# Layer 2's chunk pairs in two phases, with the second product as seven block products

### Which function is being tuned?

```python
def _moe2_ref(x, w_in, w_out):          # x 4608x512, w_in 512x2048, w_out 2048x512
    h = x @ w_in
    beta = 1.0
    neg = h <= -beta
    pos = h >= beta
    g = np.where(pos, h, np.where(neg, 0.0, (h + beta) ** 2 / (4.0 * beta)))
    return (g @ w_out).astype(np.float32)
```

### Which lines change?

A pair now runs in two phases. The first makes all eight steps of the first product and leaves the sixteen nonlinear tiles of each of the two chunks in SBUF. The second phase makes the second product, too, by the Strassen-Winograd scheme: seven block products (`block_product`), each over half of the hidden features, 512 tokens and 256 output columns, so that a matmul moves 256 columns and not 512. Per pair that is 7 x 4 x 24 = 672 matmuls of 256 columns in place of 2 x 16 x 12 = 384 of 512 columns. GpSimd makes the sums of nonlinear tiles (`s3`, `s2`, `s1`, `s4`), ScalarE and VectorE split them into a ring of three buffers (`ring_high`, `ring_low`), two tiles at a time, and they add up the output blocks from PSUM. The sums of `w_out` are made once, split, and stored in DRAM while the plain chunk is computed (`split_wo`, `sum_wo`), and `load_ops2` reads them for each block product. The splits of the next pair's inputs are made in the last three block products, 1024 columns at a time.

```diff
-    PRODUCTS = [(0, 0), (4, 2), (1, 3), (5, 5), (2, 4), (3, 1), (6, 6)]
...
+    ORDER1 = [1, 2, 6, 4, 7, 5]
+    ORDER2 = [1, 4, 2, 6, 5, 7, 3]
...
+    RING = 3
...
+    wo = nc.dram_tensor("w_out2_ops", [NPROD, P, NP, BANK], F32, kind="Internal").ap()
...
+            def load_ops2(p, k):
+
+                n = LOADS * p + NP + k
+                half, turn = load_place(n)
+                for part in range(2):
+                    if k < 2:
+                        sp.wait_ge(product_done, done1(p, NP - 2 + k, 3 if part else 5))
+                    else:
+                        sp.wait_ge(ring_used, used2(p, k - 2, 2 * part + 1))
+                    sp.dma_start(pieces(8 * half + 4 * part, 4).rearrange("p (s c) -> p s c", s=4).bitcast(F32),
+                                 wo[OPERAND2[ORDER2[k]], :, 4 * part:4 * part + 4, :]
+                                 ).then_inc(wp_loaded[2 * half + part], DMA)
...
+            def s3(p, sp):
+                pool.wait_ge(g_done, 4 * (NP * p + 2 * sp + 2))
+                nc.gpsimd.tensor_tensor(g_pair((1, 0), sp), g_pair((0, 0), sp), g_pair((1, 0), sp),
+                                        ALU.subtract).then_inc(s3_done, 1)
+
+            def s2(p, sp):
+                pool.wait_ge(s3_done, HALF_NP * p + sp + 1)
+                pool.wait_ge(ring_ready, used2(p, 1, sp))
+                nc.gpsimd.tensor_tensor(g_pair((1, 1), sp), g_pair((1, 1), sp), g_pair((1, 0), sp),
+                                        ALU.subtract).then_inc(s2_done, 1)
+
+            def s1(p, sp):
+                pool.wait_ge(s2_done, HALF_NP * p + sp + 1)
+                pool.wait_ge(ring_ready, used2(p, 0, sp))
+                nc.gpsimd.tensor_tensor(g_pair((0, 0), sp), g_pair((0, 0), sp), g_pair((1, 1), sp),
+                                        ALU.add).then_inc(s1_done, 1)
+
+            def s4(p, sp):
+                pool.wait_ge(s2_done, HALF_NP * p + sp + 1)
+                pool.wait_ge(ring_ready, used2(p, 2, sp))
+                nc.gpsimd.tensor_tensor(g_pair((0, 1), sp), g_pair((0, 1), sp), g_pair((1, 1), sp),
+                                        ALU.subtract).then_inc(s4_done, 1)
...
+            def ring_high(p, k, sp):
+                at = used2(p, k, sp) - 1
+                name = ORDER2[k]
+                if at >= RING:
+                    act.wait_ge(ring_used, at - RING + 1)
+                if name in (1, 2, 4):
+                    act.wait_ge(g_done, 4 * (NP * p + 2 * sp + 1) + {1: 1, 2: 2, 4: 3}[name])
                 else:
-                    act.wait_ge(product_done, p.times(NP * NPROD))
-                nc.scalar.copy(w_hi[:, n, 0:DM], split_input(first, o, j)).then_inc(op_hi_done, 1)
-
-            def g_high(c, f, source):
-
-                act.wait_ge(y_step, c.times(YS, f - 1 if f >= 2 else -YS + NF - 1 if f == 0 else 0))
-                nc.scalar.copy(g_hl[:, f % 2, 0, :], source).then_inc(g_hi_done, 1)
-
-            def ramp(g, n, tile, h, at):
-                act.wait_ge(sum_ready, g.times(NPROD, at))
-                nc.scalar.activation(tile, h, ACT.Relu, bias=one_bias[:, 0:1]).then_inc(pair_relu, 1)
-                act.wait_ge(pair_relu, g.times(4, n))
-                nc.scalar.activation(tile, tile, ACT.Square, scale=0.5).then_inc(pair_ramp, 1)
-
-            def pair_step(a, g, fp):
-                act.wait_ge(product_done, g.times(NPROD, 1))
-                if not g.at(0):
-                    act.wait_ge(pair_bend, g.times(4, -3))
-                nc.scalar.copy(p1_copy, pair_bank[NPROD * fp % 4]).then_inc(p1_copied, 1)
-                ramp(g, 1, act_f[:, 0, :], p1_copy, 2)
-                act.wait_ge(pair_bend, g.times(4, 1))
-                g_high(a, 2 * fp, act_f[:, 0, :])
-                ramp(g, 2, act_f[:, 1, :], h21, 4)
-                ramp(g, 3, late(2 * fp + 1), u3, 5)
-                act.wait_ge(pair_bend, g.times(4, 2))
-                g_high(a, 2 * fp + 1, act_f[:, 1, :])
-                ramp(g, 4, late(2 * fp), u2, 7)
-
-            def pair(p, a, more):
-                b = a.plus(1)
-                for s in range(NP - 1):
-                    pair_step(a, p.times_at(NP, s + 1), s + 1)
-                for f in range(NF):
-                    act.wait_ge(pair_bend, p.times(4 * NP, 4 * (f // 2 + 1)))
-                    g_high(b, f, late(f))
-                    if more:
-                        for o, j in HIGH_AT.get(f, []):
-                            op_high(False, p.plus(1), o, j)
-                if more:
-                    pair_step(b.plus(1), p.times_at(NP, NP), 0)
+                    act.wait_ge({6: s2_done, 5: s1_done, 7: s3_done, 3: s4_done}[name], HALF_NP * p + sp + 1)
+                q = {1: (0, 0), 4: (1, 1), 2: (0, 1), 6: (1, 1), 5: (0, 0), 7: (1, 0), 3: (0, 1)}[name]
+                nc.scalar.copy(ring[:, at % RING, 0], g_pair(q, sp)).then_inc(ring_hi, 1)
...
+            def ring_low(p, k, sp):
+                at = used2(p, k, sp) - 1
+                q = {1: (0, 0), 4: (1, 1), 2: (0, 1), 6: (1, 1), 5: (0, 0), 7: (1, 0), 3: (0, 1)}[ORDER2[k]]
+                dve.wait_ge(ring_hi, at + 1)
+                nc.vector.tensor_tensor(ring[:, at % RING, 1], g_pair(q, sp), ring[:, at % RING, 0].bitcast(F32),
+                                        ALU.subtract).then_inc(ring_ready, 1)
+
+            def block_sum(p, k, into, ready, op, signal):
+                dve.wait_ge(ready, p + 1)
+                dve.wait_ge(ring_used, used2(p, k, 3))
+                nc.vector.tensor_tensor(into, out_banks[ORDER2[k]], into, op).then_inc(signal, 1)
...
+                for k in range(NPROD):
+                    for sp in range(HALF_NP):
+                        if k or sp >= 2:
+                            ring_low(p, k, sp)
+                        if sp == 2 and k == 3:
+                            block_sum(p, 2, p1_o, p1_out, ALU.add, c11_done)
+                        if sp == 2 and k == 5:
+                            dve.wait_ge(p5_out, p + 1)
+                            block_sum(p, 4, u2_o, u2_out, ALU.add, u4_out)
+                        if sp == 2 and k == 6:
+                            block_sum(p, 5, p4_o, p4_out, ALU.subtract, c21_done)
+                            block_sum(p, 5, p5_o, p5_out, ALU.add, c22_done)
+                        if more:
+                            for step, o in {(4, 0): [(diff, T1), (diff, T3)], (4, 1): [(op_low, B11)], (4, 2): [(op_low, B21)],
+                                            (4, 3): [(diff, T2)], (5, 0): [(diff, T4)], (5, 1): [(op_low, T1)],
+                                            (5, 2): [(op_low, B22)], (5, 3): [(op_low, T3)], (6, 0): [(op_low, T2)],
+                                            (6, 1): [(op_low, T4)]}.get((k, sp), []):
+                                step(False, p + 1, o)
+                block_sum(p, 6, u2_o, u4_out, ALU.add, c12_done)
...
-                        pair_ops(True, At(0), f - 2)
+                        split_wo(f // 2, f % 2)
+                        if f >= 2 and f % 2 == 0:
+                            op_low(True, 0, f // 2 - 1)
+                        if f in (3, 5, 7, 9):
+                            diff(True, 0, [T1, T3, T2, T4][(f - 3) // 2])
...
-            def product(p, g, fp, n):
-
-                left, right = PRODUCTS[n]
-                bank = pair_bank[(NPROD * fp + n) % 4]
...
+            def block_product(p, k, sp):
+
+                n = LOADS * p + NP + k
+                half, turn = load_place(n)
+                name = ORDER2[k]
+                at = used2(p, k, sp) - 1
+                g = NP * (p + 1)
+                if sp % 2 == 0:
+                    pe.wait_ge(wp_loaded[2 * half + sp // 2], DMA * (turn + 1))
...
+                pe.wait_ge(ring_ready, at + 1)
+                fresh = name not in (6, 7)
+                for e in range(2):
+                    s = 2 * sp + e
+                    weights = piece(8 * half + s)
+                    w_high, w_low = weights[:, 0:DM // 2], weights[:, DM // 2:]
+                    for m in range(MT):
+                        into = out_banks[name][:, m // 2, m % 2 * (DM // 2):(m % 2 + 1) * (DM // 2)]
+                        hi, lo = [ring[:, at % RING, l, e, m * P:(m + 1) * P] for l in range(2)]
+                        for i, (lhs, rhs) in enumerate(((hi, w_high), (hi, w_low), (lo, w_high))):
+                            mm = nc.tensor.matmul(into, lhs, rhs, start=(fresh and s == 0 and m % 2 == 0 and i == 0),
+                                                  stop=(s == NP - 1 and i == 2), skip_group_check=True)
+                mm.then_inc(ring_used, 1)
+
+            def pair(p):
                 for s in range(NP):
-                    if s + 1 < NP:
-                        pair_step(a, 2 * s, p, p.times_at(NP, s + 1), s + 1)
-                    else:
-                        pair_step(a, 2 * s)
-                for s in range(NP):
-                    if s + 1 == NP and more:
```

(291 more changed lines are left out.)

256 lines of the change are left out of this document (161 added, 95 removed).

### What does the profiler show before the change?

The page is one execution under the profiler, slowest core; times in us unless marked ns, Lnnn a source line. Parts: engine busy times, 40 slices in busy tenths (PEclk is TensorE's granted clock), DMA queues, the critical chain, the costliest instruction groups (busy, mean ns, idle before and its releaser), DMA issues.

```text
span 1712.7 us, 21979 instructions
## 1 busy us (share of the span) xinstructions
PE 1700.2 (99%) x8182; PEld 1373.7 (80%) x8182; DVE 870.7 (51%) x1415; ACT 689.3 (40%) x1213; POOL 229.2 (13%) x255
## 2 busy tenths in 40 slices
PE   9999999999999999999999999999999999999999
PEld 7777777777777777777888788888888888888887
DVE  6664434434344343443544556556555755566552
ACT  5443333333333333333433434444344434444441
POOL 5333313223132231320000000000000000000000
PEclk9999999999999999999999999999999999999999
DMA  6544232233232332324654501333333233233310
GB/s 172 140 137 127 84 97 78 65 100 87 76 97 66 100 87 73 99 67 155 234 210 140 191 1 68 145 117 114 111 129 129 82 146 113 107 113 111 129 68 25
DMA packets 119651, 188.06 MB, mean 110 GB/s; under 512 B 40704, under 2 KB 77056, under 8 KB 114432
## 3 DMA queue, kind: packets, MB, share of 16 engines
q1 hardware_dynamic: 119552, 186.68, 33.5%
HBM read 135.27 MB, written 51.38 MB: 109 GB/s over the span
## 4 chain that ended last, share of the span: by engine, by line
PE 96%; DVE 2%; DMA 1%; issue 1%; ACT 0%; SPq 0%; POOL 0%; ACTq 0%; POOLq 0%
PE ps_y L1289 45%; PE ps_h L1247 25%; PE ps_a L1314 9%; PE ps_h L1314 9%; PE ps_a L1197 2%; PE ps_a L1221 2%; PE ps_a L1234 2%; PE ps_a L1211 1%; DMA wq_raw<-in_moe_w_in 0%; DVE sq_f L930 0%; PE ps_y L1129 0%; DMA xc<-attn_out_hl 0%; ACT act_f L700 0%; PE ps_a L1146 0%; DVE probs L870 0%
## 5 line engine op out<-in xcount | busy, mean ns | idle before, releaser
L1247 PE MATMUL ps_h<-xc,w_hi 128*128 128x512 f32 x1264 | 399.4, 397 | 0.4 <-DMA xc<-attn_out_hl 0.4
L1289 PE MATMUL ps_y<-w_hi,g_hl 128*128 128x512 f32 x1152 | 388.8, 389 | 1.5 <-ACT stage L720 1.5
L1289 PE MATMUL ps_y<-g_hl,w_hi 128*128 128x512 f32 x1152 | 365.6, 398 | 1.7 <-DVE g_hl L934 1.7
L930 DVE TENSOR_TENSOR sq_f<-act_f 128x512 f32<-128x512 f32 x144 | 108.4, 753 | 392.3 <-ACT act_f L700 392.3
L1247 PEld LDWEIGHTS ps_h<-xc,w_hi 128*128 128x128 f32 x1264 | 230.6, 188 | 53.8 <-issue 9.2
L1289 PEld LDWEIGHTS ps_y<-g_hl,w_hi 128*128 128x128 f32 x1152 | 209.5, 188 | 57.2 <-issue 16.7
L1289 PEld LDWEIGHTS ps_y<-w_hi,g_hl 128*128 128x128 f32 x1152 | 216.2, 188 | 46.8 <-DVE w_lo L859 1.9
L1247 PE MATMUL ps_h<-xc,w_lo 128*128 128x512 f32 x632 | 247.3, 391 | 0.0
L1289 PE MATMUL ps_y<-g_hl,w_lo 128*128 128x512 f32 x576 | 225.3, 391 | 0.0
L1289 PE MATMUL ps_y<-w_lo,g_hl 128*128 128x512 f32 x576 | 224.1, 389 | 0.0
L700 ACT ACTIVATE act_f<-ps_h 128x512 f32<-128x512 f32 x144 | 86.0, 597 | 336.5 <-PE ps_h L1247 335.7
(11 more groups left out here) (146 smaller groups left out, 1873.6 us busy)
## 6 DMA issues: line engine op xcount, KB each, us to landing
xc<-w_in_ops SPq DMA_DIRECT2D x32, 1792.0 KB, 7.3
xc<-attn_out_hl SPq DMA_DIRECT2D x32, 512.0 KB, 4.0
attn_out_hl<-xo_hl SPq DMA_DIRECT2D x56, 288.0 KB, 2.2
out<-stage SPq DMA_DIRECT2D x36, 256.0 KB, 3.5
stage<-in_moe_w_in SPq DMA_DIRECT2D x32, 256.0 KB, 3.6
stage<-in_moe_w_out SPq DMA_DIRECT2D x32, 256.0 KB, 4.5
mlp_out_hl<-stage SPq DMA_DIRECT2D x32, 256.0 KB, 2.5
w_in_ops<-wq_hl SPq DMA_DIRECT2D x8, 1024.0 KB, 5.7
```

Source lines behind the costliest of these rows:

```text
L930: nc.vector.tensor_tensor(sq_f[:, f % 2, :], act_f[:, f % 2, :], act_f[:, f % 2, :], ALU.mult).then_inc(square_done, 1)
L1247: mm = nc.tensor.matmul(ps_h[:, f % 2, :], left[:, f, kd * P:(kd + 1) * P], xc[:, buf, right, kd, :], start=(kd == 0 and n == 0), stop=(kd ...
L1289: mm = nc.tensor.matmul(ps_y[:, m, :], left, right, start=(f == 0 and n == 0), stop=(f == NF - 1 and n == 2))
```

### How long did it take before?

| | before |
|---|---|
| median of three runs | 1713.44 us |
| span of the profiled execution | 1712.7 us |
| TensorE (PE) busy | 1700.2 us, 99%, 8182 matmuls |
| TensorE weight loads (PEld) busy | 1373.7 us, 80%, 8182 loads |
| VectorE (DVE) busy | 870.7 us, 51% |
| ScalarE (ACT) busy | 689.3 us, 40% |
| GpSimd (POOL) busy | 229.2 us, 13%, none after the first half |
| chain that ended last | PE 96%, DVE 2%, DMA 1%, issue 1% |

### What was predicted before the run?

It took TensorE, busy 99% of the span, as the bound: 1713 us less 26 us for cheaper matmuls plus 8 us given back makes 1695 us; it predicted 1696 us, range 1665 to 1750 us.

### What happened to the run time?

The kernel now needs 2.6% more time.

The kernel became slower: 1758.64 us median of four runs (1756.43 to 1760.5) against 1713.8 us beside it, a ratio of 1.026 with a 95% interval of 1.0246 to 1.0275. The profiled execution has a span of 1758.6 us, 45.9 us more than before.

A forecast was written before the change was run, and what follows sets the result against it.

The forecast's parts named there:

- The bound, and where the change acts: Whole kernel: TensorE sets the time, busy 99% of the span, with the chain of waits running through it.
- The price of a narrow matmul: Second product: 0.120 us per 256-column matmul, 80.6 us per pair against 87.0 us, gaining 26 us in all.
- The rival that it named: Second product: load and matmul overlap badly, 0.15 us each, kernel near 1776 us; slower by over 0.2% had chance 0.29.
- The failed step: GpSimd's sums in the pairs: some 2.2 us per 1024 columns, 36 us per pair, ahead of their use.
- The ring running dry: Last three block products: three-buffer ring sometimes empty, VectorE's 34 us against 35 us of matmuls; 2 us in three pairs.
- The preparation of `w_out`: Plain chunk: load of `w_out` at its start, with the phase switch and a longer last sum, some 2 us more.
- the change of phase: Switch between a pair's phases: counted within some 2 us, together with the `w_out` load and a longer last sum.

### Why was the prediction wrong?

The prediction said 1696 us, faster than before, and the kernel took 1758.6 us, slower than the 1713.8 us of before. The main cause: while GpSimd makes its sums of nonlinear tiles, VectorE's splits of such tiles for TensorE take up to 3.4 us in place of 1.22 us, and with the same sums made on VectorE the kernel took 1724.0 us. That is 34.6 of the 44.8 us.

- **The bound, and where the change acts: right.** TensorE sets the end, before and after, and every other engine counts only by making it wait.
- **The price of a narrow matmul: right.** The prediction took 0.120 us for one of 256 columns with a weight load of its own, from two loads that had followed each other after 0.12 us, and the trace shows 0.1186 us where nothing disturbs it (96 in 11.39 us). The gain of 7.3 us in each of four pairs is there, 29 us against a predicted 26 us. The rival that it named, load and matmul overlapping badly at 0.15 us each, didn't come. A sentence of the Trainium skill bears on this price ("TensorE: Matmul & The Clock Gate", Back-to-back issue gap): with a stream of loads and matmuls, both set the distance. The trace doesn't contradict it at 256 columns, where one matmul costs 5.3 ns more than half of the 226.7 ns of 512 and the loads leave no gap (11.52 us busy in 11.52 us); no run parts the share of the load from that of the matmul.
- **The failed step: that GpSimd's sums cost nothing, as they are done ahead of their use.** They were, and in the trace no engine waited for one. But where GpSimd makes one sum after another, a VectorE operation with two SBUF inputs takes 3.4 us in place of 1.22 us, and GpSimd's own sum 3.38 us in place of 2.40 us. VectorE's split of a tile into the ring, the three buffers from which TensorE takes its weights, stands right ahead of TensorE. This is the main cause of the measured outcome: with the sums cut to 8 of 512 columns the kernel took 1724.2 us, and with all sums on VectorE it took 1724.0 us, against 1758.6 us. The Trainium skill has it as a rule ("SBUF — State Buffer", SBUF: two separate sides): the two engines share a port pair that is locked for a whole instruction, which concerns a VectorE operation with two SBUF inputs against a GpSimd one that reads SBUF. The trace agrees, in the exception too: a VectorE sum with one input in PSUM took 1.21 us beside a GpSimd sum.
- **The ring running dry, priced at 2 us in each of three pairs: mis-sized.** TensorE waited 32.7 us for the ring in four pairs, in the last as well (7.4 us), which has no splits for a next pair. The cause given, too much of VectorE's own work in the last three block products, was a wrong one: a split took 1.22 us undisturbed, less than the 1.38 us that the prediction counted, and with the 16 sums of each pair added to VectorE no wait for the ring was left but two per pair where the first phase gives way to the second. Those, 14.7 us in all, belong to the change of phase, which the prediction put into a sum of 2 us: the tiles of the last hidden step have yet to be combined and put through the nonlinearity while the ring is still empty.
- **The preparation of `w_out` (its loads, sums and splits in the plain chunk), some 2 us together with the change of phase and the last sum: mis-sized.** Left out alone it gave back 13.5 us, and 11.9 us where the sums were cut too. By the trace its first load starts only when the layer before has stored its output; ScalarE stood for 6.6 us for it, and TensorE behind that for 5.0 us. In the 10 us with the end of that wait (990 to 1000 us) the granted clock was 0.66. What the loads, the sums and the splits cost each wasn't parted.
- **What was missing: a wait can cost more than its length.** In each pair, behind a wait of 3.7 us, 48 narrow matmuls ran at a granted clock of 0.77 (part of it at the lower level, 1.2 of 2.4 GHz) and took 7.3 us in place of 5.8 us. Behind waits of 2.0 us the next 24 took 4.4 us in two pairs (granted clock 0.62) and 2.9 us in the other two (1.00). In the kernel before, the longest wait of this half was 1.5 us. That these stretches are part of the cost is an estimate; no run changed the clock alone. The Trainium skill's "TensorE: Matmul & The Clock Gate" (What's actually happening) has the clock given by how busy the engine was just before. The trace agrees in that each low clock named here stood behind a wait; the equal waits of 2.0 us with either clock behind them show that the length of the last wait doesn't decide it alone.

The sum as measured: 1713.8 us, less 29.2 us for the cheaper product, plus 34.5 us for GpSimd's sums beside VectorE, 13.5 us for the preparation of `w_out`, and some 26 us (by difference) mostly for the waits at the change of phase and for the first pair's transfers, gives 1758.6 us. With the sums cut and the preparation left out together the kernel took 1712.3 us, no more than the time of before. So even without its main cost the change as it is built doesn't pay.

### What carries over to other kernels?

Work moved to an idle GpSimd isn't free when VectorE works on two SBUF inputs at the same time; count it as if VectorE did it, and then it may as well do it. In a kernel whose TensorE has no gaps every new wait shows in full: when a scheme saves 4% of a stage (here 7.3 of 163 us), first price the change of phase, its first load and the fill of its buffers. Look at the operation that stands right ahead of the bounding engine and ask who else will be at its port, not only how busy its engine is.

### What did the runs show of the hardware that was not expected?

- VectorE, 1024 columns, two inputs in SBUF: 1.22 us alone, 3.4 us where GpSimd makes sum after sum; GpSimd's sum of 1024 columns 2.40 us alone, 3.38 us in such a string beside VectorE. With the sums on GpSimd VectorE was busy 970.0 us in all, with them cut to 8 columns 883.7 us: 86.3 us for 64 sums that it didn't make, against 69.2 us (952.9 - 883.7) when it made them itself.
- A VectorE sum that reads PSUM and SBUF (1.21 us) and ScalarE's copies (1.05 us) weren't slowed by GpSimd at all.
- TensorE waits of 3.1 to 5.0 us came with a granted clock of 0.66 to 0.77 in the stretch behind them, one of 2.7 us with 0.83; behind waits of 2.0 us it was 0.62 in two pairs and 1.00 in the other two, and behind 1.7 us it was 1.00.
